# First pair's short products in another order with four long fillers, and two products of keys by keys of a later pair directly behind the corner product

### What does this kernel compute?

```python
def attn(q, k, v, beta):               # q, k, v: 4 x 8 x 768 x 48
    k_n = k / (norm(k, axis=-1, keepdims=True) + 1e-06)
    state = zeros(B, H, D, D)
    for t in range(S):
        y[:, :, t] = einsum('bhd,bhde->bhe', q[:, :, t], state)
        v_old = einsum('bhde,bhd->bhe', state, k_n[:, :, t])
        state += beta[:, :, t, None, None] * einsum('bhd,bhe->bhde', k_n[:, :, t], v[:, :, t] - v_old)
    return y
def first_layer(x, w1, w2, w3, w_out): # x: 3072 x 384, d_ff 768
    return maximum(maximum(x @ w1, x @ w2), x @ w3) @ w_out
def second_layer(x, ...):              # 8 experts, two per token by noisy gates, d_ff 1024
    ...
    out[mask] += top2_w[mask, k, None] * (relu(x[mask] @ w1[e]) @ w2[e])
```

### What does the change do?

On TensorE, the second `low` product of the first pair moves in front of the first `corner`; the outputs of the first two chunks, and u of the second, are made and copied out in halves; half of the first chunk's outputs goes behind the product of the second chunk's keys and state, and the second chunk's state step goes behind its outputs, one half of it behind the transposes. The short fillers after substitution steps 18 to 29 go, as do those between the later short products; four fillers of 512 columns stand in a new function `blocks_to_rows`. That function brings the second pair's diagonal blocks into rows by products with the identity, in place of a VectorE transpose, and ScalarE copies them from PSUM. The gram products of the next pair, in tiles 1 to 3, stand directly behind `corner` in other banks, without their former waits, and VectorE copies the first of them out, not ScalarE. GpSimd does 15 in place of 12 steps of the second pair's substitution.

```diff
-        POOL_STEPS = {1: 12, 2: 11}
+        POOL_STEPS = {1: 15, 2: 11}
...
+            for i in range(HP):
+                one(1 - n, HP + i)
+                last = one(n, i)
+            return last
         def turns(one):
...
+            half_turns(one, 0)
+            return half_turns(one, 1)
...
+                return (E_BANKS, H_BANKS, H_BANKS, D_BANKS)[c]
+            return C_BANKS if c % 2 else D_BANKS
...
-            spread = {"low": 1, "corner": 2, "gram0": 3, "gram1": 4, "k0": 5, "u0": 7, "s0": 8, "k1": 10, "u1": 12,
+            spread = {"low": 1, "corner": 2, "gram0": 2, "gram1": 2, "k0": 5, "u0": 7, "s0": 8, "k1": 10, "u1": 12,
                       "s1": 13}
             tight = {"low": 1, "corner": 2, "gram0": -1, "gram1": 0, "k0": 4, "u0": 5, "s0": 6, "k1": 7, "u1": 8,
...
-            low, first = place(n - 1, "low"), place(n - 2, "gram1") + 4
+            low, first = place(n - 1, "low"), place(n - 2, "gram1") + (6 if n > 2 else 4)
             early = POOL_STEPS.get(n, 28)
             if t == 0 and n == 1:
-                return early + (Q - 1 - early) * min(i + 1, low) // low
+                return early + (Q - 1 - early) * min(max(i - 2, 0), low - 3) // (low - 3)
             if n == 2:
                 return Q - 1 if t else {17: early + 3, 18: early + 8, 19: early + 13}.get(i, Q - 1 if i > 19 else early)
...
             first_pT(0)
-            weights_low(0)
             zero_x(1)
             pool.wait_ge(s_xz, 2)
             first_pT(1)
             pool.wait_ge(p_low, 1)
             pool.wait_ge(s_off, 4)
             nc.gpsimd.tensor_copy(off[:], off_early).then_inc(s_off_moved, 1)
+            weights_low(0)
             pool_base(1)
...
-                act.wait_ge(s_blk, c + 1 if c < 4 else c)
+                act.wait_ge(s_blk, c + 1 if c < 4 else c // 2 + 3)
                 for h_ in range(2):
...
                 act.wait_ge(s_gb, cp + 1)
-                nc.scalar.activation(root[:], ag[:].rearrange("p i k -> p (i k)")[:, ::Q + 1], ACT.Sqrt,
...
+            def blocks_in_rows():
+                act.wait_ge(p_rows, 1)
+                nc.scalar.copy(row_blocks[1][:].rearrange("p (k i) b -> p k (i b)", k=2), ps[:, E_BANKS:E_BANKS + 2]
+                               ).then_inc(s_gb, 1)
...
+            def first_u_half():
+                act.wait_ge(p_u_half, 1)
+                for h_, g in half_places(0):
+                    nc.scalar.copy(u_half_rows(1, h_, g), half_products(D_BANKS, h_, g)).then_inc(s_u_half, 1)
+            def second_u_half():
+                act.wait_ge(p_u, 2)
+                h_, g = half_places(1)[0]
+                nc.scalar.copy(u_half_rows(1, h_, g), half_products(D_BANKS, h_, g)).then_inc(s_u, 1)
+            def first_y_half(n):
+                act.wait_ge(p_y if n else p_y_half, 1)
+                for h_, g in half_places(n):
+                    nc.scalar.copy(y_half_rows(0, h_, g), half_products(H_BANKS if n else D_BANKS, h_, g)).then_inc(s_y, 1)
+            def second_y_half(n):
+                act.wait_ge(p_y if n else p_y_half, 2)
+                h_, g = half_places(n)[0]
+                nc.scalar.copy(y_half_rows(1, h_, g), half_products(D_BANKS, h_, g)).then_inc(s_y, 1)
...
-            weights_high(0, 4)
+            folded_gate()
+            weights_high(0, 2)
             first_k_q()
-            folded_gate()
+            blocks_in_rows()
+            roots(1)
+            weights_high(2, 4)
             first_low(0)
             first_solve(0, 0)
             first_solve(0, 1)
             first_corner(0)
-            roots(1)
             first_low(1)
             first_solve(1, 0)
             first_solve(1, 1)
             u_out(0)
             first_corner(1)
             first_state()
-            y_out(0)
+            first_y_half(0)
             out_weights_high()
-            u_out(1)
+            first_y_half(1)
+            first_u_half()
+            second_u_half()
+            second_y_half(0)
+            second_y_half(1)
+            x_high(0)
             weights_high(4, FT)
-            y_out(1)
-            x_high(0)
...
                         if i == place(t, "corner"):
                             corner(cp)
-                            if t == 0:
-                                diagonals_of(5)
-                        if t and i == place(t, "gram0") and cp + 1 < CP:
-                            diagonals_of(c + 2)
-                        if t and i == place(t, "gram1") and cp + 1 < CP:
-                            diagonals_of(c + 3)
+                            if cp + 1 < CP:
+                                diagonals_of(c + 3)
...
+            def first_u():
+                dve.wait_ge(p_u, 1)
+                nc.vector.tensor_copy(by_bank_pair(state_u(0, 1, tokens(1))), token_products(1)).then_inc(s_u, 1)
+            def second_u_half():
+                dve.wait_ge(p_u, 2)
+                h_, g = half_places(1)[1]
+                nc.vector.tensor_copy(u_half_rows(1, h_, g), half_products(D_BANKS, h_, g)).then_inc(s_u, 1)
+            def second_y_half(n):
+                dve.wait_ge(p_y if n else p_y_half, 2)
+                h_, g = half_places(n)[1]
+                nc.vector.tensor_copy(y_half_rows(1, h_, g), half_products(D_BANKS, h_, g)).then_inc(s_y, 1)
...
-            rows_of(1)
+            norms(1, (0, 1))
             first_corner_half(0)
-            norms(1, (0,))
-            u_half(0)
+            norms(1, (2,))
+            first_u()
             first_corner_half(1)
-            norms(1, (1,))
             first_state()
-            norms(1, (2,))
             scaled_v(1)
-            weights_low(1, (0, 1))
+            weights_low(1, (0,))
             r_out(1)
-            pT_out(1, (0,))
-            weights_low(1, (2,))
-            u_half(1)
-            pT_out(1, (1,))
+            pT_out(1)
+            second_u_half()
+            weights_low(1, (1, 2))
+            second_y_half(0)
+            second_y_half(1)
             norm_columns(1)
+            weights_low(2, (0,))
+            x_low(0)
+            weights_low(2, (1, 2))
             state_out(1)
-            y_half(1)
-            weights_low(2)
-            x_low(0)
...
-                    if t == 0 and i == place(t, "corner"):
-                        diagonals_of(4)
+                    if i == place(t, "corner") + (1 if t else 0) and cp + 1 < CP:
+                        diagonals_of(c + 2)
...
-                        if i == place(t, "gram1"):
+                        if i == place(t, "corner") + (2 if t else -2):
...
-                if c >= 6:
-                    pe.wait_ge(s_diag, c)
-                if c >= 6 and c % 2 == 0:
-                    pe.wait_ge(s_corner, c // 2 * 2)
+                if c == 5:
+                    pe.wait_ge(s_state, 3)
...
+            def keep_warm_wide(bank):
+                pe.matmul(ps[:, bank].rearrange("p (a b) -> p a b", b=P), ones[:], bc(ones[:], 4), start=True, stop=True)
             def first_k_q():
                 pe.wait_ge(s_q[0], 32)
                 pe.wait_ge(s_off, 4)
...
                     return pe.matmul(ps[tokens(h), H_BANKS + a // HP, a % HP * L:a % HP * L + L],
                                      k_s[0][dims(h), a], joint[0][h][dims(h), a, D:], start=True, stop=True)
                 turns(one).then_inc(p_rp, 1)
+            def blocks_to_rows():
+                pe.wait_ge(s_diag, 4)
+                pe.wait_ge(s_const, N_CONST)
+                for i in range(Q):
+                    for g in range(4):
+                        rows = slice(g * Q, g * Q + Q)
+                        mm = pe.matmul(ps[rows, E_BANKS + i // (Q // 2), i % (Q // 2) * Q:(i % (Q // 2) + 1) * Q],
+                                       diag[rows, :, i], ident[rows, rows], start=True, stop=True)
+                    if i == Q - 1:
+                        mm.then_inc(p_rows, 1)
+                    if i % 8 == 7:
+                        keep_warm_wide(C_BANKS)
             def wide_turns(one):
...
-                turns(one).then_inc(p_u, 1)
-            def state_step(c):
-                pe.wait_ge(s_u, 2 * c + 2)
-                pe.wait_ge(s_k, c * 16 + 16)
+                if c == 1:
+                    half_turns(one, 0).then_inc(p_u_half, 1)
+                    half_turns(one, 1).then_inc(p_u, 1)
+                else:
+                    turns(one).then_inc(p_u, 1)
+            def state_step(c, halves=(0, 1)):
+                if 0 in halves:
+                    pe.wait_ge(s_u, 2 * c + 2)
+                    pe.wait_ge(s_k, c * 16 + 16)
                 if c > 1:
                     pe.wait_ge(s_pT, c + 2)
-                first = C_BANKS if c > 1 else H_BANKS
+                first = C_BANKS if c else H_BANKS
                 def one(h, a):
                     return pe.matmul(ps[dims(h), first + a // HP, a % HP * D:a % HP * D + D],
```

(136 more changed lines are left out.)

### Where does the old version spend its time?

The page is one execution under the profiler, slowest core; times in us unless marked ns, Lnnn a source line. Parts: engine busy times, 40 slices in busy tenths (PEclk is TensorE's granted clock), DMA queues, the critical chain, the costliest instruction groups (busy, mean ns, idle before and its releaser), DMA issues.

```text
span 1023.8 us, 25726 instructions
## 1 busy us (share of the span) xinstructions
PE 997.9 (97%) x10425; PEld 929.1 (91%) x10425; DVE 721.6 (70%) x1701; ACT 469.7 (46%) x700; POOL 214.8 (21%) x229
## 2 busy tenths in 40 slices
PE   8899999999999999999999999999999999999995
PEld 7888898898888888888899999999999999999995
DVE  7988795893884786543569677778677686776772
ACT  4542345226325325233363546546465465654651
POOL 0464310210120130121315221212211112212111
PEclk8899999999999999999999999999999999999998
DMA  9540320420430330116656625234352526526221
GB/s 306 129 109 2 94 53 23 129 61 3 126 85 3 78 93 2 57 42 217 220 188 179 186 43 169 47 88 122 53 156 47 170 39 172 163 55 169 40 30 24
DMA packets 71190, 101.68 MB, mean 99 GB/s; under 512 B 28608, under 2 KB 59584, under 8 KB 70720
## 3 DMA queue, kind: packets, MB, share of 16 engines
q1 hardware_dynamic: 59024, 78.10, 25.4%
q0 software_dynamic: 10992, 20.70, 10.5%
q10 hardware_dynamic: 1088, 1.65, 0.5%
HBM read 136.98 MB, written 29.51 MB: 163 GB/s over the span
## 4 chain that ended last, share of the span: by engine, by line
PE 92%; DVE 3%; ACT 3%; issue 2%; POOLq 0%; POOL 0%; ACTq 0%; DVEq 0%
PE ps L1895 43%; PE ps L2061 20%; PE ps L1944 8%; PE ps L1744 3%; PE ps L2072 3%; PE ps L1874 2%; PE ps L1850 2%; PE ps L1725 2%; PE ps L1862 2%; PE ps L1960 2%; PE ps L1784 1%; DVE prod L1176 1%; DVE x L1180 1%; PE ps L1830 1%; ACT solve L862 1%
## 5 line engine op out<-in xcount | busy, mean ns | idle before, releaser
L1895 PE MATMUL ps<-xr,wr_in 128*128 128x512 f32 x972 | 235.8, 396 | 0.3 <-ACT xr L888 0.3
L1895 PEld LDWEIGHTS ps<-xr,wr_in 128*128 128x128 f32 x972 | 178.6, 188 | 39.6 <-DVE wr_in L1298 0.5
L1895 PE MATMUL ps<-xbT,w1r 128*128 128x256 f32 x1728 | 211.6, 283 | 0.6
L1895 PEld LDWEIGHTS ps<-xbT,w1r 128*128 128x128 f32 x1728 | 209.7, 192 | 2.5 <-issue 2.1
L2061 PE MATMUL ps<-w2r,hbT 128*128 128x384 f32 x1152 | 205.9, 336 | 0.0
L2061 PEld LDWEIGHTS ps<-w2r,hbT 128*128 128x128 f32 x1152 | 198.9, 188 | 0.0
L754 POOL DMA_INDIRECT out_rows<-yb,idx x55 | 91.5, 1664 | 374.8 <-DVE yb L1524 289.1
L965 ACT ACTIVATE hbT<-ps 128x512 fp32r<-128x512 f32 x96 | 57.3, 597 | 166.6 <-PE ps L1895 163.4
L1336 DVE TENSOR_TENSOR w1r<-w1s,w1r 128x768 fp32r<-128x768 f32 x124 | 117.3, 956 | 17.2 <-ACT w1r L949 15.1
L949 ACT CAST w1r<-w1s 128x768 fp32r<-128x768 f32 x124 | 101.2, 828 | 24.8 <-DMA w1s<-in_we 24.8
L1336 DVE TENSOR_TENSOR w2r<-w2s,w2r 128x768 fp32r<-128x768 f32 x124 | 110.2, 950 | 2.0 <-ACT w2r L953 2.0
(11 more groups left out here) (232 smaller groups left out, 1125.6 us busy)
## 6 DMA issues: line engine op xcount, KB each, us to landing
w1s<-in_we SPq DMA_DIRECT2D x31, 1536.0 KB
w2s<-in_we SPq DMA_DIRECT2D x31, 1536.0 KB
xb<-rows SPq DMA_DIRECT2D x24, 402.0 KB
kv_s<-in_kv SPq DMA_DIRECT2D x24, 384.0 KB, 3.7
k_s<-in_k SPq DMA_DIRECT2D x12, 512.0 KB, 4.0
joint<-in_q SPq DMA_DIRECT2D x24, 256.0 KB
out_rows<-padrow SPq DMA_DIRECT2D x13, 384.0 KB, 4.3
w_in<-in_w_blocks SPq DMA_DIRECT2D x3, 1152.0 KB, 9.7
```

The costliest lines, as they stand in the source:

```text
L1895: mm = pe.matmul(dst, w, m, start=(opens and n == 0), stop=(closes and n == len(todo) - 1))
```

### How long did it take before?

| what | value |
|---|---|
| median time of 3 runs | 1025.61 us (1025.16 to 1026.86) |
| profiled execution | 1025.56 us, span 1023.8 us |
| TensorE (PE) busy | 997.9 us, 97% of the span |
| VectorE (DVE) busy | 721.6 us, 70% |
| ScalarE (ACT) busy | 469.7 us, 46% |
| GpSimd (POOL) busy | 214.8 us, 21% |
| share of PE in the chain that ended last | 92% |
| first product of the first layer (L1895) starts | 67.46 us |

### Did it help?

Run time stayed within half a per cent, down by 0.33%.

The change made the kernel a little faster: 1021.92 us (median of 7 runs, 1021.45 to 1022.68) against 1025.25 us (7 runs, 1023.99 to 1026.86). The ratio is 0.9967, with a 95% interval of 0.9958 to 0.9976. The profiled execution took 1021.88 us with a span of 1019.8 us, 4.0 us less than the 1023.8 us of before.

A forecast was written before the change was run, and what follows sets the result against it. TensorE, busy for 97% of the span, was taken to bound the kernel. The terms 4.4 + 2.0 - 0.8 - 0.3 = 5.3 us faster gave 1020.3 us, with 1016.8 to 1024.2 us to hold 8 times in 10.

The forecast's parts named there:

- 4.4 us off the first pair: Before the first large product: half the outputs (1.14 plus 1.05 us issue), state step (1.64), fewer fillers (about 0.6) leave the path.
- fillers and identity products that end late: Before 38.9 us: fillers and identity products may end late or leave TensorE idle; 0.3 us taken off the gain.
- The reordered low products give nothing: First pair: no gain counted for reordering, since VectorE then has norms to do before it copies the corner.
- The clock risk: Short products after 38.9 us: clock stays 0.50, about 14 us take up to half longer, about 1028 us; slower: 0.07.
- the gram products' waits in three tiles: Tiles 1 to 3: gram products no longer wait for ScalarE, 1.8 and 0.6 us in total, 2.0 us counted.
- a later second inverse: VectorE, full at 80 to 90 us, gets added work against three substitution steps fewer; 0.8 us taken off the gain.

### Why was the prediction near in time and wrong in its parts?

The time forecast was 1020.3 us, within 1016.8 to 1024.2 us; 1021.92 us was measured, and the direction was right. The gain was 3.3 us by the medians, not the 5.3 us of the forecast. That the sum came so near is luck: by the traces it had 5.5 us too much for the first pair and 2.6 us too little for the tiles, its two main terms. **The main cause of the measured gain is the new placement of the gram products in tiles 1 to 3; the first pair's new order, which was to bring most of it, cost time.** With the first pair's new order but the gram products as before the kernel took 1026.90 us, with both 1021.92 us, and the traces show 1.53 us won in each of the three tiles. With the placement alone the kernel took 1022.04 us against 1025.36 us of before, but there the three tiles account for only 2.8 of 4.6 us in the trace; the rest came with a first pair that was the old one and happened to end sooner.

- The forecast took 4.4 us off the first pair: half of the outputs behind the keys-by-state product, the state step behind the outputs, fewer fillers. This step failed. The first large product started at 68.55 us, later than the 67.46 us of before. The work did leave the path, but the path began later, at the first u products: 46.68 us, not 43.61 us. A small part of this is the substitution, which ended 0.4 us later; the forecast had 0.3 us for fillers and identity products that end late.
- The reason is a sentence of the forecast: "The reordered low products give nothing, since VectorE then has norms to do before it copies the corner." It named the right place and gave the norms no price of their own there. In the kernel before, GpSimd was idle beside VectorE's two multiplications of 32 columns (0.19 us each); now it was multiplying and copying beside them, and they took 2.02 and 1.07 us; TensorE waited 4.2 us for VectorE, 1.0 us with GpSimd held back. With GpSimd made to wait until the norms were done, they took 0.19 us each again, the u products started 6.7 us behind the end of the substitution (6.8 us before, 9.4 us after), and the first large product started at 61.61 us.
- TensorE's wait of 4.2 us also cost clock. The granted clock was 0.70 and 0.78 in 40 to 60 us, where it had been 1.00. With 16 fillers in the wait, VectorE stayed as late, the clock was 1.00, and the first large product still came at 65.53 us, 3.0 us sooner. Counted from the end of the first substitution, the first pair takes 30.6 us in the kernel before, 31.3 us after, 28.4 us with those fillers, and 25.2 us with GpSimd held back, each in one trace. So undisturbed the new order would win 5.4 us; VectorE's delay cost 3.2 us and the clock 2.9 us, 6.1 us together. The old order took 29.4 us in the kernel with the placement alone, where TensorE stood still for less time, so what the order is worth lies between 4.2 and 5.4 us, about the 4.4 us of the forecast.
- The Trainium skill, page "SBUF — State Buffer", section "Who interferes with whom", states that a VectorE instruction with two inputs in SBUF contends with a GpSimd instruction that reads SBUF, and not with one that only writes it. The trace agrees on both counts: 2.02 us beside GpSimd's multiplication, and 0.23 us for the same kind of instruction beside its memset.
- The clock risk was seen, at the wrong place. The forecast feared that the clock would stay at 0.50 because the fillers of steps 18 to 29 went. It did not: it was 0.98 in 30 to 40 us, and fell in the wait behind the first corner. That the four long fillers did this is not shown, since the clock of that stretch was 0.93 in the kernel with the placement alone, which has the old fillers, and 0.86 in the kernel with the first pair's order alone, which has the long ones. The price was also set low: the forecast had such products up to half as long again, which for 14 us of them gives about 1027.3 us, not the 1028 us it named; the u products took 3.65 us where they took 2.07 us with fillers in the wait, 76% longer.
- The forecast took 2.0 us for the gram products' waits in three tiles. The tiles gave 4.6 us, 1.53 us each. With the old places kept and only the waits, banks and copies changed, 0.93 us per tile was won (2.8 us in all); placing the two together gave 0.37 us and placing them behind corner 0.23 us per tile (1.8 us in all). This second part was missing from the sum.
- The forecast took 0.8 us off for a later second inverse. It cost nothing: the second pair's low product came 27.2 us behind the first large product, 27.4 us before. With the first pair sped up by holding GpSimd back it came after 29.4 us, and TensorE waited 1.6 us for VectorE. So such a cost did appear once the first pair was short, in a kernel in which GpSimd also began its steps later.

What stays open: the timed runs of the two kernels that repair the first pair (1020.34 and 1020.78 us) have intervals that overlap that of the change. Their traces show the mechanisms; that they are faster than the kernel after in a run of many was not shown. What made TensorE stand still without a releaser, by different amounts in different builds, is open too.

### What carries over to other kernels?

When instructions change places, don't price them at their old durations: look at what VectorE and GpSimd now do at the same moment, since here a multiplication of 32 columns took as long as GpSimd's whole instruction (2.02 us, not 0.19 us). A long wait of TensorE in a chain of short products can be paid twice: 4.2 us in the wait here, and 2.9 us in clock afterwards, so a filler belongs where the wait is and not where one was. A wait of 1.0 us, in the kernel with GpSimd held back, left the clock at 1.00. And short products between large ones were cheaper side by side: each further break in a row of large products cost TensorE about 0.2 us even without a wait.

### What did the runs show of the hardware?

- A VectorE multiplication of 128x32 elements took 0.19 us alone, 2.02 us beside a GpSimd multiplication of 64x1024 elements, and 1.07 us beside a GpSimd copy of 128x1024. Each of the two delayed ones ended within 0.1 us of the GpSimd instruction. A VectorE copy of 128x32 took 0.98 us beside GpSimd's subtractions, 0.18 us in the kernel before.
- VectorE is not always the one that takes longer: in the kernel after, a VectorE multiplication of 128x1024 elements took 1.24 us beside those subtractions (1.21 us beside an idle GpSimd), and the three subtractions took 3.88 us, where they took 2.92 us in the kernel before.
- After 4.2 us of idle TensorE, 64 matmuls that took 2.07 us took 3.65 us; the granted clock was 0.70 in that stretch of 10 us and 0.78 in the next. With fillers in the wait it was 1.00 in both.
- Nine large matmuls between short ones took 2.26 us, 18 took 4.31 us and 27 took 6.34 us, so 27 in one row cost 0.44 us less than three rows of nine. Two gram products took 2.01 us each between large products and 3.88 us together, behind corner as well as behind large products.
- TensorE stood still, with no releaser that the profile shows, at different points in different builds: 1.05 us among the first outputs in the kernel before, 0.22 us there in the kernel with the placement alone, which had 0.37 us inside a tile instead.
